# A fused delta-rule attention and two expert layers: the opening put in another order, weight splits on GpSimd, and 18 blank products on TensorE

## Chip, cores and metric

The kernel runs on one NeuronCore of a Trainium2 chip. The metric is the device time of one execution in microseconds, as a median of runs. TensorE (PE) multiplies, VectorE (DVE), ScalarE (ACT) and GpSimd (POOL) work on tiles, and SyncE's queue (SP) issues the transfers.

## What is computed

q, k and v have the shape (4, 8, 768, 48), beta (4, 8, 768); S is 768. The layers' widths are 384, 2048, 384 and 384, 768, 384.

```python
k_n = k / (norm(k) + 1e-6)
for t in range(S):
    y[:, :, t] = einsum('bhd,bhde->bhe', q[:, :, t], state)
    v_old = einsum('bhde,bhd->bhe', state, kt)
    state = state + bt * einsum('bhd,bhe->bhde', kt, vt - v_old)
x = y as (3072, 384)
x = relu(x @ w_in) ** 2 @ w_out
h = maximum(maximum(x @ w1, x @ w2), x @ w3)
out = h @ w_out2
```

## The kernel before

The sequence is cut into 12 chunks of 64 tokens, two to a round, so there are six rounds (`r` or `t`, 0 to 5). A round of attention yields 512 columns of x (128 tokens of 4 batches), with its 384 rows in three tiles of 128 (`KM` = 3). Products of the expert layers use a split of each operand into a high part (`_hi`, rounded) and a low part (`_lo`, the rest): three products for one (`split_product`).

**Steps.** Attention is a chain of steps. `K`: products of keys with keys for a chunk (`K0`, `K1` belong to round 0). ScalarE copies them to `am`, VectorE gathers them by three transposes into `gb` (`gather`). `root`, `norm`: the norms of the keys, on ScalarE and in nine VectorE instructions of which the seventh makes `nmx` and the last `prod`. `inv`: 48 VectorE instructions (`N_INV`), each waiting for the one before, that invert the 32x32 blocks. Then VectorE transposes the result into `tx` (`tct`) and, in three instructions, into `tt` (`ttt`). `X` and `T`: TensorE merges the blocks to 64x64, with copies on VectorE and ScalarE after each. `Q`: keys with queries, masked on VectorE into `mt`. GpSimd scales `bv` by `nmx`. `R`: VectorE subtracts old values from `bv` (from chunk 1 on). `V`: new values, copied by ScalarE to `vr`. `Y`: the result, copied by ScalarE to `y_hi`, its low part on VectorE. `S`: the state, added on VectorE.

**Hand-over.** SP stores `y_hi` and `y_lo` of each chunk to a scratch in HBM (8 DMAs) and, behind the second chunk of a round (`x`), loads x_hi and x_lo, one DMA each, into a single pair of tiles, once the last hidden step of the round before is done. All DMAs are issued by SP, in the order of the plan.

**Expert layer one.** 16 steps `H` (`hidden`, nine products of 128x512 each) and 16 steps `P` (`project`, nine products) for each round, P two steps behind H: H0 to H15 are round 0, H16 begins round 1, H80 round 5. Between H and P, ScalarE does relu, square and `act_hi`, GpSimd `act_lo`. The low parts of the weights are made on VectorE by seven instructions, the steps `lo` 0 to 6: three of `w_in` (128x2048) and four of `w_out` (128x1536), of which `lo` 0 to 2 lie in chain 0 and the rest among round 0's H and P steps.

**Order.** One list, `plan`, gives the order, and each engine walks through it and does its part of each step. `merged` spreads the chain of the next round between two positions of the H and P list. VectorE's order comes out of a small model (`vector_order`), which places the `inv` instructions between the others. The plan opens with

```
K0 K1 root0 Q0 X0 T0 lo0 V0 K2 lo1 Y0 S0 Q1 R1 lo2 K3 root1 V1 Y1 S1 x0
H0 H1 H2 lo3 P0 H3 P1 H4 P2 lo4 H5 P3 H6 P4 H7 lo5 P5 H8 X1 P6 T1 H9 K4 P7 K5 lo6 root2
Q2 H10 R2 P8 V2 H11 Y2 P9 S2 H12 Q3 P10 R3 H13 V3 P11 Y3 H14 S3 P12 H15 P13 P14 P15 x1
```

The banks of PSUM `att` go round in the order of the steps, so that a step waits until the two steps before it are emptied (`BEFORE`, `free_banks`). Between K4 and K5 the keys' tile `ka` has to be loaded anew.

**Expert layer two** (`hidden2`, `project2`) follows, in six rounds of six steps; at a round's end ScalarE copies the four accumulators to `x_out`, and SP stores them with eight DMAs (`output`, `out_store`).

Of the kernel before, what the change touches and what calls it, by code (L numbers as in the profile page):

```python
# [5 lines left out]
F32 = mybir.dt.float32  # L6
# [12 lines left out]
def build(nc, k_t, q_t, k_tok, v_tok, beta_blk, w_in, w_out, w1, w2, w3, w_out2, mask_in, out):  # L19
# [18 lines left out]
    with ExitStack() as ctx:  # L38
# [24 lines left out]
        with ExitStack() as mid:  # L63
# [26 lines left out]
            nmx = ab("nmx", [P, 2, BLK])  # L90

# [14 lines left out]
        QF = 4  # L106
# [27 lines left out]
        ld_x = sem("ld_x")  # L134
# [8 lines left out]
        acc2_p, yo_set, st_out = sem("acc2_p"), sem("yo_set"), sem("st_out")  # L143
# [12 lines left out]
        def chain(r):  # L156
            more = r + 1 < NR
            out = [("X", r), ("T", r)]
            if r:
                out += [("K", 2 * r + 2), ("K", 2 * r + 3), ("root", r + 1)] if more else []  # L160
                for s in (2 * r, 2 * r + 1):
                    out += [("Q", s), ("R", s), ("V", s), ("Y", s), ("S", s)]
                return out
            return out + [("lo", 0), ("V", 0), ("K", 2), ("lo", 1), ("Y", 0), ("S", 0), ("Q", 1), ("R", 1), ("lo", 2),
                          ("K", 3), ("root", 1), ("V", 1), ("Y", 1), ("S", 1)]
# [23 lines left out]
        plan = [("K", 0), ("K", 1), ("root", 0), ("Q", 0)] + chain(0) + [("x", 0)]  # L189
        for t in range(NR):  # L190
            steps = feed(t)
            if t == 0:
                for i, n in ((3, 3), (9, 4), (15, 5), (21, 6)):
                    steps.insert(i, ("lo", n))
            if t + 1 < NR:
                begin, end = (16, 31) if t == 0 else (2, 27)
# [11 lines left out]
        ring = [w for w in plan if w[0] in ON_PE and w not in (("K", 2), ("K", 3))]  # L208
# [3 lines left out]
        BANKS["K", 2] = BANKS["K", 3] = (acc[0], acc[1])  # L212

# [15 lines left out]
        def vector_order():  # L229
            us = {"K": 1.2, "X": 2.4, "T": 2.4, "Q": 1.8, "R": 1.2, "V": 1.2, "S": 1.6, "Y": 2.4, "H": 2.05, "P": 2.05}  # L230
            on_ve = {"X": 1.2, "T": 1.2, "Q": 1.4, "R": 1.1, "S": 1.1, "Y": 1.4, "lo": 2.1, "weights2": 2.3, "split": 1.8}
# [15 lines left out]
            for what, i in plan:  # L247
                if what in us:
# [9 lines left out]
                    pe += us[what] * (2 if i < 2 and what not in "HP" else 1)  # L258
                if what == "root":
                    flush(i, ("gather", 2))  # L260
                    todo += [("norm", i, 0, 3.2)] + inverse_work(i)
                    free["norm", i, 0] = max(pe, ve) + 1.0
# [3 lines left out]
                if what in on_ve:  # L266
# [3 lines left out]
                    if not (what == "R" and i == 0):  # L270
# [20 lines left out]
        def _(sp):  # L291
# [36 lines left out]
            def y_store(s):  # L328
                at = s // 2 * TT_ + s % 2 * NG * P
                for g in range(NG):  # L330
                    for src, dst, done in ((y_hi, yh_v, yh_set), (y_lo, yl_v, yl_set)):
                        sp.wait_ge(done, 2 * s + g + 1)
                        for e in range(2):
# [3 lines left out]
                                         ).then_inc(st_y, 16)  # L337

            def x_load(t):
                sp.wait_ge(st_y, N_ST * 2 * (t + 1))  # L340
                if t:
# [778 lines left out]
```

## Time and profile before

| | |
|---|---|
| runs | 944.28, 949.21, 950.31 us, median 949.21 |
| the profiled execution | 947.5 us, of it the profile's span 945.7 |
| TensorE products | 856.3 us busy, 91% of the span |
| VectorE | 467.0 us, 49% |
| ScalarE | 324.7 us, 34% |
| GpSimd | 157.2 us, 17% |
| mean granted clock of TensorE | 0.977 |

The profile shows one execution. Its times are counted from the start of the span. Busy time of TensorE is that of pipelined products, which overlap. A released wait is named by what came last. The granted clock is the share of 2.4 GHz that the record gives; 0.50 is the level of 1.2 GHz.

### The profile page before, as it was taken

The page shows a single profiled execution, that of the slowest core. Times are in us where ns is not written, and L with a number is a line of the kernel's source. Part 1 is how long each engine was busy: PE and PEld are TensorE (multiplying, and loading weights), DVE is VectorE, ACT ScalarE, POOL GpSimd, SP SyncE. Part 2 cuts the span into 40 slices and gives each one's busy share as a digit, 9 for nine tenths or more (in the row PEclk, how much of TensorE's full clock was granted, in tenths as well). Part 3 has the DMA queues.
Part 4 walks back from the last instruction along what each step waited for, and adds up shares of the span by engine and source line. Part 5 has one row for each costly group of instructions (what it writes and reads, how often), then busy time and mean ns, then how long its engine had stood idle before and what let it go on. Part 6 is the DMA issues. An engine that isn't in the chain of part 4 may idle for free.

```text
span 945.7 us, 22265 instructions
## 1 busy us (share of the span) xinstructions
PE 856.3 (91%) x9916; PEld 716.7 (76%) x9916; DVE 467.0 (49%) x641; ACT 324.7 (34%) x535; POOL 157.2 (17%) x114
## 2 busy tenths in 40 slices
PE   3055598999999999999999999999999999999996
PEld 3054487788877878788878887888888888888885
DVE  5985996884886288538831111213223232323221
ACT  3321243345434443443343345642121212221211
POOL 1000231232332132213222223330000000000000
PEclk9997798999999999999999999999999999999998
DMA  9415301451225132403230218002020202010001
GB/s 285 137 46 146 96 2 43 128 169 35 80 61 167 35 99 73 134 19 103 80 124 19 69 38 320 12 1 100 1 67 1 67 1 53 15 31 3 17 18 33
DMA packets 46384, 69.21 MB, mean 73 GB/s; under 512 B 4560, under 2 KB 29008, under 8 KB 45904
## 3 DMA queue, kind: packets, MB, share of 16 engines
q1 hardware_dynamic: 46288, 67.78, 24.0%
q8 instruction: 78, 1.28, 0.6%
q14 instruction: 18, 0.15, 0.1%
HBM read 48.89 MB, written 18.87 MB: 72 GB/s over the span
## 4 chain that ended last, share of the span: by engine, by line
PE 85%; DVE 6%; DMA 4%; issue 2%; SPq 1%; ACT 1%; POOL 1%; POOLq 0%; ACTq 0%; DVEq 0%
PE att L830 31%; PE hid L830 28%; PE acc L830 25%; DMA x_lo<-x_lo_scratch 2%; DVE gb L619 1%; POOL act_lo L434 1%; SPq L335 1%; DMA ka<-in_k_t 1%; DMA w_raw<-in_w 1%; DVE rw L662 1%; DVE tb L666 1%; DVE rw L691 1%; DMA x_lo_scratch<-y_lo 0%; DVE tt L712 0%; ACT act_hi L450 0%
## 5 line engine op out<-in xcount | busy, mean ns | idle before, releaser
L434 POOL TENSOR_TENSOR act_lo<-act,act_hi 128x512 fp32r<-128x512 f32 x96 | 136.6, 1423 | 383.7 <-ACT act_hi L450 383.7
L450 ACT ACTIVATE act_hi<-act 128x512 fp32r<-128x512 f32 x132 | 83.3, 631 | 247.8 <-DVE act L818 143.7
L830 PE MATMUL hid<-x_hi,w_in_hi 128*128 128x512 f32 x288 | 118.6, 412 | 13.3 <-DMA x_lo<-x_lo_scratch 13.3
L830 PE MATMUL acc<-act_hi,w_out_hi 128*128 128x512 f32 x288 | 117.1, 407 | 1.7 <-POOL act_lo L434 1.1
L830 PE MATMUL hid<-x_lo,w_in_hi 128*128 128x512 f32 x288 | 114.9, 399 | 0.0
L830 PE MATMUL hid<-x_hi,w_in_lo 128*128 128x512 f32 x288 | 114.5, 398 | 0.0
L830 PE MATMUL acc<-act_hi,w_out_lo 128*128 128x512 f32 x288 | 112.5, 391 | 0.0
L830 PE MATMUL acc<-act_lo,w_out_hi 128*128 128x512 f32 x288 | 112.4, 390 | 0.0
L818 DVE TENSOR_TENSOR act<-att,act 128x512 f32<-128x512 f32 x54 | 37.3, 692 | 141.7 <-PE att L830 141.7
L509 ACT ACTIVATE act<-hid 128x512 f32<-128x512 f32 x96 | 57.4, 597 | 140.1 <-PE hid L830 137.5
L830 PEld LDWEIGHTS hid<-x_hi,w_in_hi 128*128 128x128 f32 x288 | 55.5, 193 | 27.7 <-DMA x_lo<-x_lo_scratch 15.2
L830 PEld LDWEIGHTS acc<-act_hi,w_out_hi 128*128 128x128 f32 x288 | 54.0, 187 | 16.8 <-POOL act_lo L434 4.6
L830 PEld LDWEIGHTS hid<-x_hi,w_in_lo 128*128 128x128 f32 x288 | 55.6, 193 | 12.2
L830 PEld LDWEIGHTS hid<-x_lo,w_in_hi 128*128 128x128 f32 x288 | 55.5, 193 | 10.7
L830 PEld LDWEIGHTS acc<-act_hi,w_out_lo 128*128 128x128 f32 x288 | 54.1, 188 | 11.7
L830 PEld LDWEIGHTS acc<-act_lo,w_out_hi 128*128 128x128 f32 x288 | 54.1, 188 | 10.0
L511 ACT ACTIVATE act<-act 128x512 f32<-128x512 f32 x96 | 60.6, 632 | 3.1
L619 DVE STREAM_TRANSPOSE gb<-am 32x1024 f32<-32x1024 f32 (+1 forms) x18 | 35.2, 1955 | 50.0 <-ACT am L450 49.6
L830 PE MATMUL att<-tx,am 32*32 32x32 f32 x768 | 14.7, 199 | 38.6 <-DVE tx L703 38.6
L830 PE MATMUL att<-x_hi,w_lo 128*128 128x512 f32 x126 | 49.2, 391 | 0.0
L830 PE MATMUL att<-x_lo,w_hi 128*128 128x512 f32 x126 | 49.2, 391 | 0.0
L830 PE MATMUL att<-x_hi,w_hi 128*128 128x512 f32 x126 | 49.0, 389 | 0.0
(115 smaller groups left out, 1461.4 us busy)
## 6 DMA issues: line engine op xcount, KB each, us to landing
kb<-in_k_t SPq DMA_DIRECT2D x24, 192.0 KB, 3.3
qb<-in_q_t SPq DMA_DIRECT2D x24, 192.0 KB, 3.4
bv<-in_v_tok SPq DMA_DIRECT2D x12, 384.0 KB, 3.1
kn<-in_k_tok SPq DMA_DIRECT2D x12, 384.0 KB, 3.3
x_hi_scratch<-y_hi SPq DMA_DIRECT2D x48, 96.0 KB, 2.5
x_lo_scratch<-y_lo SPq DMA_DIRECT2D x48, 96.0 KB, 2.2
x_hi<-x_hi_scratch SPq DMA_DIRECT2D x6, 768.0 KB, 4.4
x_lo<-x_lo_scratch SPq DMA_DIRECT2D x6, 768.0 KB, 6.0
```

Of the source, the lines that this page charges most:

```text
L335: sp.dma_start(dst[(e + g) % 2][:, :, at + P * g:at + P * g + P], src[rows, g].bitcast(F32).rearrange("d (n b) t -> d n (b t)", b=NB)).the ...
L434: nc.gpsimd.tensor_tensor(act_lo[:, i % 2, :], act[:, i % 2, :], act_hi[:, i % 2, :].bitcast(F32), ALU.subtract).then_inc(gl_set, 1)
L450: return nc.scalar.activation(dst, src, ACT.Copy, scale=scale)
L509: nc.scalar.activation(r, hid[i % 2][:, :], ACT.Relu).then_inc(relu_set, 1)
L511: nc.scalar.activation(r, r, ACT.Square).then_inc(g_set, 1)
L619: nc.vector.transpose(gb[rows, :].rearrange("p (i j) -> p i j", j=BLK), am[rows, :, cols].rearrange("p u i -> p i u")).then_inc(gb_set, 1)
L662: nc.vector.tensor_tensor(view(rw, KW, 0, (i * i, 2), (i, i), (1, i)), view(tb, GW, 0, (HALF, 2), (BLK, i), (1, i)), view(gb, GW, i * BLK, ...
L666: nc.vector.tensor_reduce(out=view(tb, GW, i, (HALF, 2), (BLK, i)), in_=view(rw, KW, 0, (i * i, 2), (i, i), (1, i)), op=ALU.add, axis=AX_X ...
L691: nc.vector.tensor_tensor(view(rw, KW, 0, *dims), view(tb, GW, HALF + lo, (0, SUB), (1, QR), (BLK, cnt)), view(rw, KW, Z, (SUB, SUB), (0, ...
L818: nc.vector.tensor_tensor(a, hid2[(3 * i + j) % 4][:, :], a, ALU.max).then_inc(max_set, 1)
L830: return nc.tensor.matmul(dst, lhsT, rhs, start=start, stop=stop)
```

## The change

The plan now opens with

```
K0 K1 root0 norm0 Q0 X0 lo0 lo1 lo2 T0 mask0 K2 V0 K3 Y0 S0 Q1 R1 V1 root1 Y1 norm1 S1 x0
H0 H1 H2 P0 H3 P1 H4 P2 H5 P3 H6 P4 H7 P5 H8 P6 H9 P7 X1 H10 K4 P8 T1 H11 K5 P9 root2
Q2 H12 R2 V2 P10 Y2 H13 S2 P11 Q3 H14 R3 P12 V3 H15 Y3 S3 P13 P14 P15 x1
```

and from H16 on it is the old one. VectorE's order of round 0: gather, norm, inverse, `tx`, one transpose of `tt`, X0, two transposes, T0, the mask of Q0, Y0, S0, one transpose of gather 1, Q1, R1, two transposes, Y1, norm 1, S1, inverse 1. In round 1 it does 32 instructions of inverse 2 ahead of S3 (33 before) and 16 behind it.

- The seven low parts of weights go from VectorE to GpSimd, each in four parts: `w_in` behind X0 in the plan, `w_out` behind S0. GpSimd's scaling of `bv` waits for the end of the inverse instead of for `nmx`.
- TensorE multiplies a blank 128x128 tile by itself 8 times at the start, and 10 times ahead of X0, after the last but two instructions of the inverse. Q0, S0 and S1 use the banks `hid`.
- The first x: the `y_lo` of the first two chunks is stored, and its halves of x_lo are loaded, from ScalarE's queue; x_hi is loaded by halves from SP's. The query loads 2 and 3 wait for all of it. H0 waits for these four loads, the twelve parts of `w_in_lo` and S1's addition.
- Later loads of x are six DMAs, by thirds, each awaited by the product that needs it.
- At the end of each round of layer two the accumulators are signalled one by one, and copied by ScalarE (0, 2) and VectorE (1, 3); SP stores each as it is there.

```diff
-            out = [("X", r), ("T", r)]
             if r:
+                out = [("X", r), ("T", r)]
                 out += [("K", 2 * r + 2), ("K", 2 * r + 3), ("root", r + 1)] if more else []
+                if r == 1:
+                    out[1], out[2] = out[2], out[1]
...
-                begin, end = (16, 31) if t == 0 else (2, 27)
+                begin, end = (17, 29) if t == 0 else (2, 27)
...
+            def x_first(j):
+                sp.wait_ge(st_y0[0], N_ST // 2 * (j + 1))
+                cols = slice(NG * P * j, NG * P * j + NG * P)
+                sp.dma_start(x_hi[:, :, cols].bitcast(F32), xh_v[:, :, cols]).then_inc(ld_x0, 16)
...
-                sp.dma_start(x_hi[:, :, :].bitcast(F32), xh_v[:, :, cols]).then_inc(ld_x, 16)
-                sp.dma_start(x_lo[:, :, :].bitcast(F32), xl_v[:, :, cols]).then_inc(ld_x, 16)
+                for k in range(KM):
+                    sp.dma_start(x_hi[:, k, :].bitcast(F32), xh_v[:, k, cols]).then_inc(ld_x[k], 16)
+                    sp.dma_start(x_lo[:, k, :].bitcast(F32), xl_v[:, k, cols]).then_inc(ld_x[k], 16)
...
-                sp.wait_ge(yo_set, t * NSUB + NSUB)
                 for s in range(NSUB):
+                    sp.wait_ge(yo_set[s % 2], NSUB // 2 * t + s // 2 + 1)
...
-                pool.wait_ge(nmx_set, r + 1)
+                pool.wait_ge(inv_step, N_INV * (r + 1))
...
+            def weights(n):
+                src, raw, hi, lo = pieces[n]
+                pool.wait_ge(w_hi_set, n + 1)
+                for part in range(W_PARTS):
...
+                    nc.gpsimd.tensor_tensor(to, a, b.bitcast(F32), ALU.subtract).then_inc(w_lo_set, 1)
...
-                if what == "Q" and i == 0:
-                    scaled_values(0)
-                elif what == "S" and i + 1 < NS:
+                if what == "X":
+                    scaled_values(2 * i)
+                elif what == "S" and i % 2 == 0:
                     scaled_values(i + 1)
+                    if i == 0:
+                        for n in range(KM, NW):
+                            weights(n)
+                elif what == "lo":
+                    weights(i)
...
+            def low_first(s):
+                for g in range(NG):
+                    ae.wait_ge(yl_set, 2 * s + g + 1)
+                    for e in range(2):
+                        nc.scalar.dma_start(yl_v[(e + g) % 2][:, :, at:at + P],
+                                            y_lo[CK * e:CK * e + D, g].bitcast(F32).rearrange("d (n b) t -> d n (b t)", b=NB)
+                                            ).then_inc(st_y0[1], 16)
+                ae.wait_ge(st_y0[1], N_ST // 2 * (s + 1))
+                nc.scalar.dma_start(x_lo[:, :, cols].bitcast(F32), xl_v[:, :, cols]).then_inc(ld_x0, 16)
...
+                elif what == "S" and i < 2:
+                    low_first(i)
...
+            def output(t):
...
+                for s in range(1, NSUB, 2):
+                    ve.wait_ge(acc2_p, NSUB * (NF2 * t + NF2 - 1) + s + 1)
+                    nc.vector.tensor_copy(x_out[:, DM * s:DM * s + DM], acc2[s][:, 0:DM]).then_inc(yo_set[1], 1)
...
                 if i == 0:
-                    pe.wait_ge(w_lo_set, KM)
+                    pe.wait_ge(ld_x0, 64)
+                    pe.wait_ge(w_lo_set, W_PARTS * KM)
+                    pe.wait_ge(s_set, 4)
...
+            def keep_busy(count):
+                for _ in range(count):
+                    mm(acc[2][:, 0:P], blank[:, :], blank[:, :])
+            pe.wait_ge(zeros_set, 1)
+            keep_busy(8)
+            pe.wait_ge(zeros_set, 3)
             for what, i in plan:
+                if what == "X" and i == 0:
+                    pe.wait_ge(inv_step, N_INV - 2)
+                    keep_busy(10)
```

## Rows read from the trace of the kernel before

**Rows 1.** Waits of TensorE: us in total, times, longest us

```profile
PE att L830 <- DVE tx L703: 38.6, 1, 38.6
PE hid L830 <- DMA x_lo<-x_lo_scratch: 13.3, 2, 11.4
```

**Rows 2.** The chain that ended last, 94 to 163 us: start us, us, what

```profile
94.89 2.04 DMA x_lo_scratch<-y_lo
...
105.29 9.18 PE hid L830 x27
114.47 2.04 PE acc L830 x9
...
158.62 4.05 PE hid L830 x9
```

**Rows 3.** Timeline of TensorE, round 1: start us, us, engine, line, tiles

```profile
138.88 2.21 PE L830 MATMUL att<-tx,am 32*32 32x32 f32 x128
...
153.26 1.16 PE L830 MATMUL att<-ka 48*64 48x64 f32 x64 [2.13 <-DMA ka<-in_k_t]
```

**Rows 4.** Stretches of TensorE: from:to, us, busy (count), granted clock, DMA share, GB/s

```profile
159.00:161.00 2.00, 2.00 (x6) 0.50 0.00 0
```

**Rows 5.** The chain that ended last, at the last load of x and at the end

```profile
482.29 8.04 PE hid L830 x27
...
934.66 1.86 PE acc L830 x9
```

**Rows 6.** Timeline of SP's queue at the end

```profile
938.74 4.96 SPq L364 DMA_DIRECT2D out<-x_out  x8
```

**Rows 7.** Timeline of ScalarE and VectorE, opening, and VectorE's `prod` of round 1

```profile
16.89 1.29 DVE L735 TENSOR_TENSOR mt<-att,mask 128x512 f32<-128x512 f32 x2
16.89 0.26 ACT L454 ACTIVATE sq<-gb 128x32 f32<-128x32 f32 x1 [4.79 <-DVE gb L619]
...
19.98 2.52 DVE L643 TENSOR_TENSOR prod<-rdb 128x1024 f32<-128x1024 f32 x1
...
166.71 1.23 DVE L643 TENSOR_TENSOR prod<-rdb 128x1024 f32<-128x1024 f32 x1
```

**Rows 8.** Timeline of the opening, from `tx` to the merges

```profile
51.36 1.91 DVE L703 STREAM_TRANSPOSE tx<-gb 128x1024 f32<-128x1024 f32 x1
...
53.41 3.62 PE L830 MATMUL att<-tx,am 32*32 32x32 f32 x128 [38.57 <-DVE tx L703]
...
61.92 0.68 DVE L727 TENSOR_SCALAR tt<-att 32x512 f32<-32x512 f32 x1 [0.41 <-PE att L830]
```

**Rows 9.** Timeline of the opening, gather of round 1 to norm 1

```profile
78.69 5.73 DVE L619 STREAM_TRANSPOSE gb<-am 128x1024 f32<-128x1024 f32 x3
...
89.57 1.09 ACT L450 ACTIVATE y_hi<-att 112x512 fp32r<-112x512 f32 x2 [4.10 <-PE att L830]
...
99.69 0.17 DVE L626 TENSOR_SCALAR sq<-sq 128x32 f32<-128x32 f32 x1
```

**Rows 10.** DMA issues: tiles, queue, operation, count, KB each, median us to landing

```profile
kn<-in_k_tok SPq DMA_DIRECT2D x12, 384.0 KB, 3.3
```

**Rows 11.** Timeline of GpSimd and VectorE side by side

```profile
111.54 1.29 POOL L434 TENSOR_TENSOR act_lo<-act,act_hi 128x512 fp32r<-128x512 f32 x1 [8.53 <-ACT act_hi L450]
...
190.86 1.48 POOL L428 TENSOR_TENSOR bv<-bv,nmx 128x768 f32<-128x768 f32 x1
...
111.77 1.37 DVE L662 TENSOR_TENSOR rw<-tb,gb 128x288 f32<-128x288 f32 x1
...
191.58 1.29 DVE L760 TENSOR_TENSOR y_lo<-att,y_hi 112x512 fp32r<-112x512 f32 x2 [1.99 <-ACT y_hi L450]
```

**Rows 12.** Timeline of VectorE and TensorE, state addition of S3 to X2

```profile
194.59 1.02 DVE L752 TENSOR_TENSOR st<-att,st 112x384 f32<-112x384 f32 x2 [0.59 <-PE att L830]
...
210.45 2.14 DVE L703 STREAM_TRANSPOSE tx<-gb 128x1024 f32<-128x1024 f32 x1
...
213.93 2.21 PE L830 MATMUL att<-tx,am 32*32 32x32 f32 x128
```

More of the change, by code:

```diff
@@ L90, in build @@
             nmx = ab("nmx", [P, 2, BLK])
+            blank = ab("blank", [P, P])
         with ExitStack() as raw:
@@ L163, in chain @@
                 return out
-            return out + [("lo", 0), ("V", 0), ("K", 2), ("lo", 1), ("Y", 0), ("S", 0), ("Q", 1), ("R", 1), ("lo", 2),
-                          ("K", 3), ("root", 1), ("V", 1), ("Y", 1), ("S", 1)]
+            return [("X", 0), ("lo", 0), ("lo", 1), ("lo", 2), ("T", 0), ("mask", 0), ("K", 2), ("V", 0), ("K", 3), ("Y", 0),
+                    ("S", 0), ("Q", 1), ("R", 1), ("V", 1), ("root", 1), ("Y", 1), ("norm", 1), ("S", 1)]
         def feed(t):
@@ L207, in build @@
         BANKS, BEFORE = {}, {}
-        ring = [w for w in plan if w[0] in ON_PE and w not in (("K", 2), ("K", 3))]
+        ring = [w for w in plan if w[0] in ON_PE and w not in (("Q", 0), ("K", 2), ("K", 3), ("S", 0), ("S", 1))]
         for i, w in enumerate(ring):
@@ L245, in flush @@
                     out.append(todo.pop(0)[:3])
-            for what, i in plan:
+            for w in plan:
+                what, i = w
                 if what in us:
@@ L257, in vector_order @@
                         pe = max(pe, ve)
-                    pe += us[what] * (2 if i < 2 and what not in "HP" else 1)
+                    pe += 2.5 if w == ("X", 0) else us[what] * (2 if i < 2 and what not in "HP" else 1)
                 if what == "root":
                     flush(i, ("gather", 2))
-                    todo += [("norm", i, 0, 3.2)] + inverse_work(i)
-                    free["norm", i, 0] = max(pe, ve) + 1.0
+                    todo += [("norm", i, 0, 3.2)] * (i > 1) + inverse_work(i)
+                    free["norm" if i > 1 else "inv", i, 0] = max(pe, ve) + 1.0
                 elif what == "K" and i % 2 == 1:
@@ L269, in vector_order @@
                     ve = max(ve, pe) + on_ve[what]
-                    if not (what == "R" and i == 0):
+                    if w not in (("R", 0), ("Q", 0)):
                         out.append((what, i, 0))
@@ L330, in y_store @@
                 for g in range(NG):
-                    for src, dst, done in ((y_hi, yh_v, yh_set), (y_lo, yl_v, yl_set)):
+                    for src, dst, done in ((y_hi, yh_v, yh_set), (y_lo, yl_v, yl_set))[:1 if s < 2 else 2]:
                         sp.wait_ge(done, 2 * s + g + 1)
@@ L418, in _ @@
         def _(pool):
-            for buf in (tt[:, :, :], st[:, :, :, :]):
+            for buf in (blank[:, :], tt[:, :, :], st[:, :, :, :]):
                 nc.gpsimd.memset(buf, 0.0).then_inc(zeros_set, 1)
@@ L793, in _ @@
                     merge(i)
-                elif what == "Q":
+                elif what in ("Q", "mask"):
                     query_scores(i)
@@ L801, in _ @@
                     result_low(i)
-                elif what == "lo":
-                    weights(i)
                 elif what == "weights2":
```

104 lines of the change are left out of this document (67 added, 37 removed).

## The prediction

> **What bounds the kernel now.** I read the waits of TensorE first. In 945.7 us its one long wait is the 38.6 us for `tx` [rows 1]: while VectorE inverts the first blocks, TensorE has nothing to do. Next I read the timeline of the opening. Then the chain that ended last, which runs through TensorE from H0 at 105.29 [rows 2] on, so everything ahead of H0 is lost time for that engine, and behind it only gaps count. The gaps are the K5 wait of round 1 with the slow clock behind it [rows 3, 4], the last load of x [rows 5] and the tail behind the last product [rows 6]. Most of the change lies ahead of H0.
>
> **Opening up to the first inverse.** ScalarE's root is ready at 16.89 + 0.26 = 17.15, but VectorE does the mask of Q0 first, 1.29 us from 16.89 [rows 7]. The mask now stands behind T0, so norm 0 starts 0.9 us earlier. `prod` took 2.52 us beside GpSimd's scaling of `bv`, which `nmx` had just released, and 1.23 us in round 1, where GpSimd was not at `bv` [rows 7]. GpSimd now waits for the end of the inverse: 1.3 us gained. `tx`, done at 51.36 + 1.91 = 53.27 [rows 8], comes at 51.1.
>
> **The blank products.** The first 8 run from about 0.9 us, after a memset, and end well before K0's keys land: nothing. The 10 wait for the step before the last reduction of the inverse. The trace has no 128x128 blank. The nearest rows bound it: X0's 128 products of 32x32 in 3.62 us [rows 8], 0.03 us each, and a 128x512 product at the low clock, 0.45 us (9 in 4.05 [rows 2]). So 10 cost 0.3 to 4.5 us, and `tx` is some 4.4 us away: they fit, or overrun by 0.1. I take 4 us, the full-array row being nearer, hidden by VectorE's last reduction, product and transpose. If that cover is gone they cost X0 what they overrun. The granted clock reads 1.00 at X0, yet its 128 products took 3.62 us against 2.21 us for X1 [rows 3, 8]: X0 ran at the 1.2 GHz level. Warm, X0 and T0 save 1.4 us each, but VectorE's line is the limit there: between `tx` and the end of the merges (61.92 + 0.68 = 62.6) it took 9.3 us [rows 8], of which three transposes of 2.1 to 2.2, copies and merges (1.3 and 1.4) are 9.0. So the gain is 0.3 us there, and with the lead of 2.2 us V0 is released at about 60.5. The mask follows (1.3), behind it Y0. TensorE's order is T0, K2, V0, K3, Y0. K2 fills the hole, but K3's keys are only loaded after K2: about 4 us. Warm, K3 runs at 62 to 64; cold, at 65 to 67, and all behind it is 2.5 us later. This is what the blanks are worth.
>
> **From V0 to Y1.** The three splits of `w_in` and one of `w_out` leave VectorE. More matters that ScalarE stood at the root of round 1 behind the gather of 5.73 us from 78.69 [rows 9] before it could copy V1. Now V1 comes ahead of the root, and only two of three transposes lie behind R1. Counting on: Y0 64.2 to 65.4, its `y_lo` to 68, S0 to 69, a transpose (2) and the mask of Q1 (1.3) to 72, R1 on both engines to 74, V1 to 75, its copies to 77, Y1 to 79.5 warm, to 83 cold. I take 80.4. Before, Y1 ended at 89.57, where `y_hi` starts [rows 9].
>
> **From Y1 to H0.** Before, 15.7 us: four pairs of stores in one queue, 2.04 us to land, and 8.36 us from there for the load of all of x [rows 2]. Now the first half of x is loaded long before, and `y_lo` goes out on ScalarE's queue. Copies and subtraction take 2.0, the rest of the issues 1.2, landing 2.1, the last issue 0.5, and the load of 384 KB 3.3 by the row of `kn` [rows 10], up to 4.4 with its twin beside it: 9.1 to 10.2, I take 9.6. ScalarE's issue cost isn't in the trace: between SP's 0.45 us each, taken here, and 2.0, which adds 3 us at most. **H0 at 90.0, 15.3 us earlier** (between 88 and 94). Behind ScalarE's two waits for stores are queued V1's copies, needed only at 75, and H0's relu: neither is held. H0 also waits for S1's addition on VectorE, which stands behind norm 1 and `prod`: 2.0 for `y_lo`, 3.2 for the norm, the 3 us charged below, 1.0 for itself, 9.2 in all, so it is late next: what norm 1 costs above that charge, H0 pays. On SP, `kn`, `kb` and `bv` stand behind the first load of x; they have over 4 us.
>
> **GpSimd's new work.** A 128x512 subtraction took it 1.29 us [rows 11]. Twelve parts of `w_in`: 15.5 us, from 50.6 to 66. Then `bv` 1 (1.5), needed by R1 at 73. Then 16 parts of 128x384 of `w_out`, 1.0 us each in proportion, at most 1.29: 16 to 21 us, so till 84 to 89. P0 needs the first of them and `act_lo` 0, which is queued behind all 16; P0 comes at 90 + 9.2 = 99. So 10 us are left: nothing on the path. What VectorE does beside it matters too. A product of two SBUF tiles took 1.37 us beside `act_lo`, where its longer neighbours take 0.5; but the subtraction from PSUM at 191.58, beside `bv` at 190.86, took its usual 1.29 for two [rows 11]. Between 51 and 66 VectorE has transposes (one input) and ten operations of which one input comes from PSUM: by the row at 191.58 I take nothing; were all ten held like the one at 111.77, 0.9 each, it would be 9 us. The Trainium skill (SBUF — State Buffer, on the shared port pair) says that GpSimd and VectorE exclude each other there only where VectorE has two SBUF inputs or a two-port mode. By that rule, and the trace agrees, the price here is nothing, and the 9 us are out. Norm 1 and `prod`, beside `w_out`, I charge 3 us.
>
> **Round 1.** Inverse 1 took from 99.69 to X1 at 138.88 [rows 3, 9], 39.2 us. It now starts at 82.5: with 4 us more (charge and S1) it is ready by 126. X1 now has 18 steps ahead of it: 9.18 for three and 15 x 2.04 [rows 2] put it at 129.8: 4 us of slack. K5 has two steps and T1 between it and K4, over 6 us; its keys need 4.4: the wait of 2.13 us goes, with the slow stretch behind it (the granted clock 0.50, nine products 4.05 instead of 2.04 [rows 2, 4]). But the chain is laid into 12 steps instead of 15. R2 waits for the mask of Q2 behind a gather (1.3), V2 stands right behind R2 (1.2), S3 right behind Y3 (1.4). In sum S3 ends some 91.4 us behind H0, two steps further on than before (89.2). Then VectorE has 16 instructions of inverse 2 left where it had 15: before, from S3's addition (195.6) to the end of `tx` 17.0 us, and 1.3 more to X2 [rows 12]; now 18.2 and X2 at once. TensorE has only 14.4 us of work there, so the later load of x (H16 waits some 3 us, by thirds) is absorbed. X2 = 90 + 91.4 + 19.3 = 200.7 against 213.93: **13.2 us gained, 2.1 given back.**
>
> **Rounds 2 to 4** keep their order: nothing. **The last load of x** makes H80 wait 13.3 - 11.4 = 1.9 us [rows 1], and then 27 products take 8.04 instead of 6.12, three times 2.04 [rows 2, 5]. By thirds H80 starts without the 1.9 us and the clock should hold: gain 0.5 to 3.5, I take 2.9. **Tail:** SP issues 8 stores in 4.96 us from 938.74 [rows 6]. The first accumulator is ready 0.6 us behind 934.66 (1.86 for three [rows 5]), its copy 0.5 later, so SP starts at 935.8: 2.9 us gained (at least 1, if an issue waits for each copy).
>
> **Sum:** 13.2 + 2.9 + 2.9 = 19.0. Span 945.7 - 19.0 = 926.7; the profiled execution itself took 947.5, so 928.5. The median of the runs is 1.7 above that: **930 us**.
>
> **Rivals.**
> - *The denser chain and the cold clock give more back* (0.20): the waits of 1.2 to 1.4 us at R2, V2 and S3 drop the clock as the one of 2.13 did. That one cost 2.0 us in nine products and 1.3 in the 64 of Q2: 2 to 3.5 us for each fall, two or three falls: 934 to 938. For it: [rows 3, 4]. Against it: the chain before had short waits too and stayed warm.
> - *The blanks do not warm X0, or too early* (0.15): opening as cold as before, 2.5 us: 932 to 933. The change then does less than it says.
> - *The hand-over stays long* (0.10): ScalarE issues slowly or the 1 KB rows of half an x load slowly; H0 at 96: 936. For it: half of x has runs half as long, and ScalarE's issues have no row.
> - *GpSimd becomes the bound, slower than before* (0.04): P0 stands behind 50.6 + 28 parts + 1.5. It is reached from 1.67 us a part on; at 2.33 the whole gain is gone, at 2.7 the kernel is 1% slower, 959. One `act_lo` is 1.29, so it takes twice the row. The Trainium skill (GPSIMD Engine Reference, engine selection) speaks for VectorE in elementwise work, as GpSimd is about twice as slow with two inputs; measured on 128x512 that is already in the 1.29.
> - *Better than forecast* (0.10): the clock holds from the blanks to H0 and through round 1: 3 to 5 us less, 925 to 927.
> - *As forecast* (0.41): 926 to 933.
>
> **The numbers.** The measurement tells about 1% from no change, 9.5 us, so 939.7 is the bound of "faster". The range runs from the best case less the spread of the runs, 921, to the hand-over case with one cold fall on it, 941. Beyond it lie GpSimd's case and some of the sums of two rivals. Faster 0.86, within 1% 0.10, slower 0.04.
>
> **What would show it.** Right: `prod` 0 at 1.2 us, `tx` near 51; X0 in 2.2 to 2.6 us; V1's copies ahead of the root; H0 near 90; GpSimd free of weights before 90; no wait at K5; X2 near 201, released by `tx`; no wait at H80; the first store issued about one microsecond before the last product ends. Wrong: P0 waiting for `w_out_lo` or for `act_lo` 0, 0.50 of the clock between 145 and 190, a load of half of x longer than 5 us.

## The result and the profile after

| | before | after |
|---|---|---|
| median of four runs each | 947.73 us | 936.38 us |
| ratio, 95% interval | | 0.988, 0.9839 to 0.9922 |
| the profiled execution | 947.5 us | 934.0 us |
| its span | 945.7 us | 932.2 us |
| TensorE products | 856.3 us | 859.4 us |
| VectorE, ScalarE, GpSimd | 467.0, 324.7, 157.2 us | 454.0, 319.6, 184.7 us |
| mean granted clock | 0.977 | 0.957 |

The kernel is 1.2% faster (0.8 to 1.6% by the interval). 930 us were forecast, 6.4 us too few, with 921 to 941 as the range. The spans differ by 13.5 us where the sum had 19.0. By the medians the gain is 11.3 us: the profiled execution after is the fastest of its four (934.0 to 937.8), so some 2 us of the 13.5 are spread between executions.

The waits of TensorE (engine, what it waited for, us in total, times, longest us) answer to [rows 1]. "Issue" is idle time that the profile gives no releaser for.

```profile
PE acc L891 <- DVE rw L744: 30.0, 1, 30.0
PE hid L891 <- DMA x_lo<-x_lo_scratch: 13.0, 2, 9.3
PE att L891 <- issue: 10.0, 8, 2.0
```

The long wait for `tx` now ends at the 10 blank products. The two waits for x that are left stand at H0 (9.3) and at H16; the one at H80, 1.9 before, is gone.

The timeline of TensorE in the opening (start us, us, engine, line, tiles, count, and in brackets the idle time before and its releaser) answers to [rows 8]:

```profile
0.99 3.78 PE L891 MATMUL acc<-blank 128*128 128x128 f32 x16 [0.99 <-POOL blank L435]
5.16 1.16 PE L891 MATMUL att<-ka 48*64 48x64 f32 x64 [0.39 <-DMA ka<-in_k_t]
...
45.28 4.28 PE L891 MATMUL acc<-blank 128*128 128x128 f32 x20 [30.00 <-DVE rw L744]
49.89 2.09 PE L891 MATMUL att<-tx,am 32*32 32x32 f32 x121 [0.33 <-DVE tx L756]
53.53 0.42 PE L891 MATMUL att<-tx,am 32*32 32x32 f32 x7 [1.55 <-issue]
...
78.80 0.88 PE L891 MATMUL att<-mt,vr 64*48 64x64 f32 x48
81.72 0.44 PE L891 MATMUL att<-mt,vr 64*48 64x64 f32 x16 [2.05 <-issue]
```

Each 128x128 blank is two records here, and so is every fp32 product of the small steps: the 128 of X0 are 64 products, the 64 of K0 are 32. Counts of small products are counts of records from here on. The first 8 blanks take 3.78 us and end right ahead of K0. The 10 take 4.28 us, and X0 behind them runs its products at the pace of X1 (2.09 us for 121, against 3.62 for 128 before). But 121 records into X0, and 48 records into Y1's second half, TensorE stands still for 1.55 and 2.05 us, in the middle of a step.

The stretch of T0 (from:to, us, busy of five engines, granted clock, DMA share, GB/s) shows the level of 1.2 GHz behind the first of the two:

```profile
53.90:57.50 3.60, 3.59 (x129) 3.48 (x128) 3.46 (x3) 1.18 (x2) 3.60 (x4) 0.50 0.02 5
```

The chain of waits from the hand-over to H0 answers to [rows 2]:

```profile
85.37 3.57 DMA x_lo_scratch<-y_lo
88.96 4.16 DMA x_lo<-x_lo_scratch
93.17 8.12 PE hid L891 x27
```

GpSimd's timeline, then VectorE's, in the opening, answer to [rows 7, 11]:

```profile
49.32 14.79 POOL L454 TENSOR_TENSOR w_in_lo<-w_in_raw,w_in_hi 128x512 fp32r<-128x512 f32 x12
...
67.29 15.35 POOL L454 TENSOR_TENSOR w_out_lo<-w_out_raw,w_out_hi 128x384 fp32r<-128x384 f32 x16
```

```profile
17.68 1.23 DVE L696 TENSOR_TENSOR prod<-rdb 128x1024 f32<-128x1024 f32 x1
...
84.19 0.17 DVE L679 TENSOR_SCALAR sq<-sq 128x32 f32<-128x32 f32 x1
```

GpSimd's row of weights ends at 82.64 and norm 1 begins at 84.19. They miss each other by 1.5 us.

Round 1 and the end of it, TensorE's timeline with two lines of VectorE's (the first three lines answer to [rows 3], the last two to [rows 12]), and a stretch of it, which answers to [rows 4]:

```profile
152.46 1.29 DVE L788 TENSOR_TENSOR mt<-att,mask 128x512 f32<-128x512 f32 x2
153.25 1.15 PE L891 MATMUL att<-st,kb 48*64 48x48 f32 x64 [1.55 <-issue]
155.66 1.96 PE L891 MATMUL att<-bv,tt 64*64 64x48 f32 x64 [1.27 <-DVE bv L796]
...
196.42 0.77 PE L891 MATMUL hid<-x_hi,w_in_hi 128*128 128x512 f32 x1 [3.66 <-DMA x_lo<-x_lo_scratch]
...
202.41 2.13 DVE L756 STREAM_TRANSPOSE tx<-gb 128x1024 f32<-128x1024 f32 x1
...
206.47 2.21 PE L891 MATMUL att<-tx,am 32*32 32x32 f32 x128
```

```profile
155.00:162.00 7.00, 6.33 (x93) 4.95 (x97) 5.40 (x17) 1.01 (x3) 0.00 (x0) 0.52 0.38 116
```

The wait at K5 is gone; waits at R2 and V2 have come, and TensorE is at its level of 1.2 GHz behind them. The one at R2 has no releaser in the profile, but R2 begins right behind the first of the two masks of Q2 (two in 1.29 us from 152.46), which stand behind the gather. `tx` 2 is done at 204.54 and X2 begins 1.9 us later: it does not wait for `tx`. Then SP's queue at the end, which answers to [rows 6]:

```profile
925.21 4.96 SPq L373 DMA_DIRECT2D out<-x_out  x8
```

**Where the 13.5 us come from.** H0 came 12.1 us earlier (105.29 to 93.17). From H0 to X2 it took 113.3 us where it had taken 108.6: 4.7 given back, so X2 gained 7.5. From X2 to H80 2.1 more (268.36 to 266.29), H80's 27 products 1.9 (8.04 to 6.14), and the tail behind the last product 2.65 (8.65 to 6.0). 0.55 was lost between H80's block and the last product.

### The profile page after: what moved, and what is told of

Its sections match the earlier page's. It is cut to its first block, busy times and chain, and to the rows that moved or that the text cites. A ratio compares the mean times of both kernels' runs of the same rounds, so it can differ in the third digit from the quotient of the medians.

```text
span 932.2 us, 22384 instructions
## 1 busy us (share of the span) xinstructions
PE 859.4 (92%) x9952; PEld 719.9 (77%) x9952; DVE 454.0 (49%) x646; ACT 319.6 (34%) x523; POOL 184.7 (20%) x143
## 3 DMA queue, kind: packets, MB, share of 16 engines
q8 instruction: 78, 1.28, 0.6%
## 4 chain that ended last, share of the span: by engine, by line
PE 87%; DVE 5%; DMA 3%; issue 2%; SPq 1%; POOL 1%; ACT 1%; ACTq 0%; POOLq 0%; DVEq 0%
PE att L891 31%; PE hid L891 29%; PE acc L891 27%; DMA x_lo<-x_lo_scratch 1%; POOL act_lo L460 1%; DMA ka<-in_k_t 1%; DVE gb L672 1%; DMA x_lo_scratch<-y_lo 1%; DVE rw L715 1%; DVE tb L719 1%; DVE rw L744 1%; DMA qb<-in_k_t 1%; SPq L339 1%; DVE rw L733 0%; DVE tb L748 0%
## 5 line engine op out<-in xcount | busy, mean ns | idle before, releaser
L460 POOL TENSOR_TENSOR act_lo<-act,act_hi 128x512 fp32r<-128x512 f32 x96 | 133.9, 1396 | 394.3 <-ACT act_hi L481 394.3
L891 PE MATMUL acc<-act_lo,w_out_hi 128*128 128x512 f32 x288 | 113.3, 393 | 0.0
L891 PE MATMUL hid<-x_hi,w_in_lo 128*128 128x512 f32 x288 | 113.3, 393 | 0.0
L891 PE MATMUL att<-w_in_hi,w_lo 128*128 128x512 f32 x117 | 45.8, 392 | 0.0
```

Source lines behind the costliest of these rows:

```text
L460: nc.gpsimd.tensor_tensor(act_lo[:, i % 2, :], act[:, i % 2, :], act_hi[:, i % 2, :].bitcast(F32), ALU.subtract).then_inc(gl_set, 1)
L891: return nc.tensor.matmul(dst, lhsT, rhs, start=start, stop=stop)
```

## The experiments

Each is a change to the kernel after. Spans are those of the profiled execution (932.2 after). Where a ratio is given, it is to the kernel before on the same chip; where none is, one execution was measured. Executions with the same opening differ: H0 came at 93.06 to 96.55 us in the kernel after and in three of its variants that leave the opening as it is, so a difference of 3 us at H0 alone shows no cause.

### Are the blanks worth their 2.5 us?

All 18 are taken out.

```diff
-            keep_busy(8)
...
-                    keep_busy(10)
```

> The changed kernel without any of its 18 blank products; nothing else differs. Theory: the first 8 are worth 1.4 us, because K0 and K1 took 1.16 us each behind them instead of 1.98 and the gather began at 9.64 instead of 11.04; the 10 are worth at most 1 us, because the clock they raised was lost in the gap of 1.55 us inside X0. Expected here: K0 and K1 at 1.98, gather at 11.0, tx done at 51.1, X0 in 3.6 us without a gap inside, H0 between 94 and 96, time 2 us above the changed kernel (938). Rival (the prediction): the first 8 are worth nothing and the 10 are worth 2.5 us: gather would begin at 9.6 as with them, and V0 2 to 3 us later behind tx than in the changed kernel.

935.9 us, ratio 0.9887 (0.9865 to 0.991), span 931.6, H0 at 92.88: no slower than with them, where 938 were expected. The two intervals leave some 4 us open, so the stages have to decide.

```profile
50.84 3.48 PE L891 MATMUL att<-tx,am 32*32 32x32 f32 x123 [36.30 <-DVE tx L756]
...
82.12 1.00 PE L891 MATMUL hid<-vr,kn 64*48 64x48 f32 x19
83.46 1.25 PE L891 MATMUL hid<-vr,kn 64*48 64x48 f32 x45 [0.33 <-issue]
```

X0 is slow again and starts 0.95 us later, as K0 and K1 are slow too (1.99 us each instead of 1.16). But X0 has no gap, and the one of Y1 has moved into S1, where it costs 0.33 us. K2 begins at 57.66 (57.62 with the blanks), K3 at 63.92 (63.41), and Y1 ends at 82.4 (82.2; 83.2 to 85.8 in the three variants with this opening). What the blanks give, they take back in gaps.

### What are the gaps?

The 10 blanks multiply the same in three wide instructions (512, 512 and 256 columns), so in 6 records instead of 20.

```diff
-                    keep_busy(10)
+                    for n in (4, 4, 2):
+                        mm(acc[2][:, 0:P * n], blank[:, :], blank[:, :].rearrange("p (o c) -> p o c", o=1).to_broadcast([P, n, P]))
```

> The 10 narrow blank products (20 pairs of load and product in the trace) are replaced by 3 wide ones over 512, 512 and 256 columns: the same columns, 6 pairs. Theory: the gap of 1.55 us inside X0 (behind its 121st product) is TensorE waiting for its instructions: the trace has one packet of the instruction queue, 16 KB, that starts at 50.9, and 16 KB are 128 pairs of 64-byte instructions; products at the high clock use them up faster than they come. With 14 pairs less ahead of it the same place lies 7 products inside T0, where TensorE waits anyway. Expected: X0 without a gap in 2.2 us, T0 at the high clock if the wait between is short, V0 at about 59.5 instead of 60.8, H0 1 to 1.5 us earlier. Rival: the gap belongs to the work (a bank, an operand, the clock changing level): it stays behind the 121st product whatever lies ahead of it.

```profile
45.47 4.63 PE L891 MATMUL acc<-blank 128*128 128x512 f32 x6 [29.88 <-DVE rw L744]
50.05 2.29 PE L891 MATMUL att<-tx,am 32*32 32x32 f32 x128
52.89 0.28 PE L891 MATMUL att<-tt,tx 32*32 32x32 f32 x6 [0.54 <-DVE tx L772]
54.21 2.99 PE L891 MATMUL att<-tt,tx 32*32 32x32 f32 x104 [1.05 <-issue]
```

933.67 us, 0.9869 (0.9849 to 0.989), span 932.0. X0 has no gap and V0 came at 59.42, as expected, but T0 is slow and H0 came at 93.10: K3 waited 2.25 us for its keys, which are loaded behind K2. With 14 records fewer ahead, the gap left X0's 121st product for T0's 6th (13 on), and Y1's moved from its 48th to its 62nd (14 on). So a gap belongs to a place in TensorE's row of instructions and not to an operand. T0 is also slow in the version below that has all blanks wide, where X0 has no gap (3.50 us, granted clock 0.65), so the gap is not shown to be what drops the clock. The list of DMA queues between 50 and 54 us of the kernel after shows one packet, begun at 50.9:

```profile
q8 instruction: 1, 0.02, 1.8%
```

In the whole profile 78 such packets carry 1.28 MB, so one is 16 KB of instructions. TensorE has 9952 products and as many weight loads in the profile, so 255 to a packet if all 78 are TensorE's. It went on 2.6 us behind the packet's start in X0 (53.53), 2.7 in Y1 (79.0 to 81.72). The same holds in the other runs: at all 24 gaps inside the steps of the opening, in the kernel after and its twelve variants, TensorE went on 2.3 to 2.8 us behind the start of such a packet. The Trainium skill (Advanced Engine Details and Errata, ISA Cache) says that instructions are kept in lines of 16 KB, 256 instructions; the packet's size and the count agree. 128 products with their loads take 2.2 us at the high clock (64 take 1.1), so the row is used up faster than it comes.

Then 14 tiny blanks behind the wide ones, to bring the number of instructions back:

```diff
+                    for _ in range(14):
+                        mm(acc[2][0:BLK, 0:BLK], blank[0:BLK, 0:BLK], blank[0:BLK, 0:BLK])
```

> As the kernel with the wide blank products, with 14 products of 32x32 behind them, so that 20 or more pairs stand ahead of X0 again, while TensorE does the same columns. Theory of the instructions: the gap is back inside X0, near its 121st product. Rival (the gap comes from how long or how warm TensorE was): no gap inside X0, as with the wide ones alone.

```profile
53.10 2.51 PE L891 MATMUL att<-tt,tx 32*32 32x32 f32 x105
55.88 0.85 PE L891 MATMUL att<-tt,tx 32*32 32x32 f32 x23 [0.27 <-issue]
...
81.19 0.99 PE L891 MATMUL att<-mt,vr 64*48 64x64 f32 x27 [0.64 <-issue]
```

935.32 us, span 933.5. A miss: no gap near X0's 121st. A tiny blank too is two records, so 34 stood there instead of 20, and the packet came at 46.4 instead of 50.9. The next places show: three runs with the narrow blanks have a gap behind T0's 119th too, and here it stands behind its 105th, 14 earlier; Y1's is behind its 34th instead of its 48th, 14 earlier. The places hold; whether time is lost there depends on when the packet comes, and what sets that stays open.

### Why was round 1 denser than forecast?

The chain of round 1 begins at place 13 of the steps instead of 17, so it has 16 steps to lie in.

```diff
-                begin, end = (17, 29) if t == 0 else (2, 27)
+                begin, end = (13, 29) if t == 0 else (2, 27)
```

> Round 1's chain is spread from position 13 to 29 of the H and P list instead of 17 to 29: X1 comes four steps earlier. Inverse 1's tx was done at 120.9 and X1 began at 131.8, so VectorE is ready. Theory: the dense chain costs the waits of 1.55 and 1.27 us at R2 and V2 and the slow clock from 154.9 to 161.7 (3.4 us): with more steps between them these go, 4 to 6 us gained by X2, time 931 to 933. Rival: X2 is set by VectorE's inverse 2 and by the load of x behind S3, which stay where they are: less than 1.5 us gained.

```profile
50.96 3.98 PE L891 MATMUL att<-tx,am 32*32 32x32 f32 x128
```

931.99 us, 0.9849 (0.9828 to 0.987), span 930.2. The interval overlaps that of the kernel after, so this reading rests on the stage. This execution's opening was late (H0 96.55, its Y1 gap 2.61 us, and the same ten blanks left X0 at the low clock, 3.98 us), but H0 to X2 took 108.2 us instead of 113.3: 5.1 us. It is more than spread: in the six other runs with the chain begun at place 17 and the GpSimd work not doubled the stretch took 111.5 to 115.7 us, in the three begun at 13 105.0 to 108.2. X1 came 32.5 us behind H0 instead of 38.7 and did not wait for `tx` (which was ready at 120.9 in the kernel after, 11 us ahead of X1). V2's wait and the slow stretch went with it (granted clock 1.00 from 155 to 180); what remained of these was the wait for the mask of Q2, at R2:

```profile
150.51 1.15 PE L891 MATMUL att<-st,kb 48*64 48x48 f32 x64 [1.53 <-issue]
```

### Can the clock be carried over the hand-over?

The version above, with four wide blanks behind S1 and three once the last `y_lo` has landed.

```diff
+                    wide_blanks(4)
+                    pe.wait_ge(st_y0[1], N_ST)
+                    wide_blanks(3)
```

> The kernel with the chain of round 1 begun at 13, and TensorE kept busy between S1 and H0 by blank products of 512 columns: 4 behind S1, 3 more once the last half of y_lo has landed. Theory: H0 to H2 took 8.12 us instead of 6.12 because TensorE had idled 9 us and its clock was at 0.50; if it doesn't idle they take 6.1, and 2.0 us are gained. Expected: H0 to H2 in 6.1 to 6.8 us, time 930.0 against 932.0 with the chain begun at 13 alone. Rival: the blank products run at the low clock (1.85 us each, as the wide ones ahead of X0 did) and overrun the landing of x: H0 later by up to 3 us, time 932 to 934.

```profile
95.39 6.42 PE hid L891 x27
```

927.1 us, 0.9756 (0.9707 to 0.9805), span 925.9. The first 27 products took 6.42 us instead of 8.12 (8.13 in the version above), and H0 to X2 105.1.

Then the opening's 18 narrow blanks are made wide as well: 10 records instead of 36.

```diff
-            keep_busy(8)
+            wide_blanks(2)
...
-                    keep_busy(10)
+                    wide_blanks(2)
+                    keep_busy(1)
```

> As the version that begins the chain at place 13 and adds blank products behind S1 and behind the last y_lo (927.1 us, span 925.9), with all 18 narrow blanks of the opening replaced by wide ones: two of 512 columns for the first 8, two of 512 and one of 128 for the 10. All is computed. If the gaps of TensorE in X0, T0 and Y1 are its instructions arriving late, fewer instructions ahead of them move every gap later in the row: no gap in X0, and the one of 2 to 2.6 us in Y1 falls behind Y1, into the wait for the memory round trip or the blanks there. Then H0 begins at 92 to 94 us (95.4 there) and the time is 924 to 926.5. If the gap in Y1 belongs to what stands in front of Y1 (the copies of V1), it stays, with H0 at 95 to 96 and 926.5 to 928.

```profile
79.35 1.84 PE L891 MATMUL att<-mt,vr 64*48 64x64 f32 x60
...
81.04 0.38 PE L891 MATMUL hid<-vr,kn 64*48 64x48 f32 x8
82.11 1.46 PE L891 MATMUL hid<-vr,kn 64*48 64x48 f32 x55 [0.69 <-issue]
```

923.64 us, 0.9761 (0.9731 to 0.9792), span 921.6, H0 at 91.50. The gap sits behind S1's 9th product: Y1's 48th plus the 26 records left out would be S1's 10th. It costs 0.69 us there instead of 2.06. The ratio doesn't tell the two versions apart; both beat the kernels before and after, with intervals that do not overlap that of the kernel after.

### Loads of x by thirds, the tail, the root

Each undone alone. First, the later loads of x in one piece:

```diff
-                for k in range(KM):
-                    sp.dma_start(x_hi[:, k, :].bitcast(F32), xh_v[:, k, cols]).then_inc(ld_x[k], 16)
+                sp.dma_start(x_hi[:, :, :].bitcast(F32), xh_v[:, :, cols]).then_inc(ld_x[0], 16)
...
-                        pe.wait_ge(ld_x[k], 32 * t)
+                        pe.wait_ge(ld_x[0], 32 * t)
```

> The changed kernel with the loads of x for rounds 1 to 5 in one piece again (two DMAs, all products wait for both). Theory: H80 waits 1.9 us again and 27 products behind it take 8.0 us instead of 6.14, so X2 to the end is 4 us longer; at H16 the wait grows from 3.66 to 5 or more, which shows at X2 as some 1.5 us. Expected span 936 to 938. Rival: the thirds bring nothing because the DMA engines are the limit and the last third lands when the whole would; then H80 still waits near 1.9 us in the changed kernel's own trace less than in this one by under 0.5 us, and the span stays at 932 to 933.

```profile
200.51 0.77 PE L890 MATMUL hid<-x_hi,w_in_hi 128*128 128x512 f32 x1 [6.15 <-DMA x_lo<-x_lo_scratch]
```

```profile
471.61 5.95 DMA x_lo<-x_lo_scratch
```

938.99 us, span 937.2. X2 to H80 took 267.15 (266.29), and H80's 27 products 6.38 (6.14): 1.1 of the 4.0 us that this place had gained. The clock hardly fell, as H80 waited only 0.72 us: the load took 5.95 us and not the 7.6 of the profile before. So one execution gives thirds 1.1 us there, and the rest of the 4.0 is how long the single load was in that profile (it began 260.7 us behind X2, here 261.1). At H16 the load in one piece took 7.67 us instead of 5.82 and the wait was 6.15 us instead of 3.66, as expected; H0 to X2 took 115.4 us instead of 113.3, so up to 2.1 us more may be due to the thirds, though a run with thirds took 115.7. The other 2 us of this run's span lie ahead of H0 (95.13), where the edit touches nothing.

Second, the old end of a round of layer two: ScalarE copies all four accumulators once all are done.

```diff
-                    sp.wait_ge(yo_set[s % 2], NSUB // 2 * t + s // 2 + 1)
+                sp.wait_ge(yo_set[0], NSUB // 2 * (t + 1))
+                sp.wait_ge(yo_set[1], NSUB // 2 * (t + 1))
```

> The changed kernel with ScalarE alone copying all four accumulators at the end of each round of layer two, after the last product, and SP waiting for all four. Theory: the copies and the stores no longer overlap the last products: from the last product to the end 8.7 us instead of 6.0, span 934.5 to 935; rounds 0 to 4 of layer two are unchanged. Rival: the stores queue up behind each other so that nothing is won by starting early: under 1 us of difference.

```profile
928.06 4.96 SPq L374 DMA_DIRECT2D out<-x_out  x8
```

937.1 us, span 935.1. The last product ended at 926.3, within 0.1 us of the kernel after, and SP began at 928.06 instead of 925.21. The tail is 8.8 us instead of 6.0: 2.8 us, where the forecast had 2.9.

Third, on ScalarE alone, root 1 goes ahead of V1's copies again.

```diff
-                    ("S", 0), ("Q", 1), ("R", 1), ("V", 1), ("root", 1), ("Y", 1), ("norm", 1), ("S", 1)]
+                    ("S", 0), ("Q", 1), ("R", 1), ("root", 1), ("V", 1), ("Y", 1), ("norm", 1), ("S", 1)]
```

> As the kernel after, with one place changed in the order of round 0: on ScalarE the root 1 stands ahead of V1's copies again, as before the change (VectorE's order is unchanged). All is computed. By the theory that the opening is as early as V1 and root 1 let it be, V1's copies wait for the root, which waits for the gather of the scores (done about 79.5 us in the kernel after, where V1's copies were at 75.5 to 76.8): Y1 ends 2 to 3 us later, H0 begins at 95.5 to 97 us (93.17), and the span is 934.5 to 936 (932.2). If the exchange is worth nothing, H0 stays at 92.5 to 93.5.

```profile
80.10 0.26 ACT L485 ACTIVATE sq<-gb 128x32 f32<-128x32 f32 x1 [10.73 <-DVE gb L672]
80.26 0.86 ACT L481 ACTIVATE vr<-att 128x384 f32<-128x384 f32 x2
```

936.92 us, span 935.1. V1's copies stand at 80.26 (76.77), H0 at 96.88 (93.17). R1 was 0.9 us later by itself. From the start of V1's products to its copies it is now 3.9 us, where it was 1.3: the exchange of two places is worth 2.6 us there, and 2.8 by H0.

### How far is GpSimd from being the bound?

Every part of the weights is worked twice on GpSimd, first into a spare tile.

```diff
+                    nc.gpsimd.tensor_tensor(x_out[:, TT_ * (spares % KM):TT_ * (spares % KM) + width], a, b.bitcast(F32),
+                                            ALU.subtract).then_inc(spare_set, 1)
```

> The changed kernel with every weight part on GpSimd computed twice (the first of each pair into a spare tile), as if GpSimd needed 2.2 to 2.5 us a part. This prices the rival in which GpSimd becomes the bound. Expected by the prediction's mechanism: the 12 parts of w_in end near 79 instead of 64, bv 1 comes at 80 instead of 66, so R1 and all behind it, H0 too, is 6 to 7 us later (100); the 16 parts of w_out then end at 113, so P0 waits about 5 us more. Span 942 to 946. Rival: GpSimd's work is far from the path and the span grows by less than 2 us.

```profile
90.56 1.29 DVE L822 TENSOR_TENSOR y_lo<-att,y_hi 112x512 fp32r<-112x512 f32 x2 [3.95 <-ACT y_hi L488]
91.77 20.47 DVE L686 TENSOR_SCALAR sq<-sq 128x32 f32<-128x32 f32 x1
```

956.02 us, span 954.2, slower than before (949.63 on that chip), where 942 to 946 were expected. An operation over 32 elements a partition, 0.17 us in the kernel after, held VectorE until GpSimd's row ended at 112.2. S1's addition stands behind it, so H0 came at 116.27. The same with a semaphore wait of each GpSimd part on the one before:

```diff
+                    if spares:
+                        pool.wait_ge(w_lo_set, spares)
...
+                    pool.wait_ge(spare_set, spares + 1)
```

> As the kernel after, but every GpSimd part of w_in and w_out is worked twice (first into a spare tile), as in the run with the doubled parts, and here each part besides waits on a semaphore for the one before it. All is still computed. There the doubled parts ran without a break until 112.2 us, and a TENSOR_SCALAR of VectorE over 32 elements, begun at 91.77, took 20.47 us; H0 began at 116.27. Theory A (VectorE's operation is kept out only while GpSimd instructions follow each other without a wait between): it gets in within 1 to 2 us, norm 1 and the addition of S1 go on as before, H0 begins at 96 to 99 us (the biases 1 still come 6 us late by the longer row of w_in), the span is 936 to 941. Theory B (any work in progress on GpSimd keeps it out): the 20 us stay, H0 at 115 or later, span 953 to 958.

```profile
93.49 0.68 DVE L687 TENSOR_SCALAR sq<-sq 128x32 f32<-128x32 f32 x1
...
100.81 0.83 DVE L723 TENSOR_TENSOR rw<-tb,gb 128x2 f32<-128x2 f32 x1
101.67 0.16 DVE L727 TENSOR_REDUCE tb<-rw 128x2 f32<-128x2 f32 x1
```

```profile
101.44 0.79 PE L899 MATMUL hid<-x_hi,w_in_hi 128*128 128x512 f32 x1 [7.58 <-DMA x_lo<-x_lo_scratch]
123.79 0.77 PE L899 MATMUL acc<-act_hi,w_out_hi 128*128 128x512 f32 x1 [13.25 <-POOL act_lo L468]
```

The 20.47 us became 0.68, and H0 came at 101.44: here VectorE was shut out only while GpSimd's instructions followed each other without a wait. The times of the expectation were a miss (958.79 us, span 957.0). The short two-input operations of the inverse in SBUF now wait for the end of a part (0.83 us where the first takes 0.16; the reductions take their 0.16). GpSimd pays too: three of its parts took 1.85 to 2.09 us instead of 1.00. Longer by this and by its own waits, its row ended at 121.7 us, so P0 waited 13.25 for `act_lo` 0. That is the prediction's rival, GpSimd as the bound; but in the run without waits it was norm 1 that decided, long before P0.

### Is the move of the weights to GpSimd worth anything?

They go back to VectorE as seven single instructions: two behind the mask of Q0, one behind R1, three behind S1's addition, one in round 1. The list of steps grows by these, so the chain of round 1 is laid between places 20 and 33, which are the same steps.

```diff
+            def weights(n):
+                src, raw, hi, lo = pieces[n]
+                ve.wait_ge(w_hi_set, n + 1)
+                nc.vector.tensor_tensor(lo, raw, hi.bitcast(F32), ALU.subtract).then_inc(w_lo_set, 1)
```

> As the kernel after, with the seven low parts of the weights back on VectorE as single instructions (2.29 us for a third of w_in, 1.75 for a quarter of w_out by the kernel before): two thirds of w_in behind the mask of Q0, the third one behind R1, three quarters of w_out behind S1's addition, the last in round 1. GpSimd scales bv alone. All is computed. Theory A (in this order VectorE has idle time for them: 6.0 us ahead of y_lo 0, 3.7 us ahead of y_lo 1, and tx 1 is ready 11 us before X1): H0 stays at 92.5 to 94 us, X1 at 131 to 133, no wait for VectorE at P0, span 931 to 934, ratio within 0.5% of the kernel after: the move to GpSimd is worth nothing here. Theory B (VectorE's line is tight in the opening and in round 1, and the move carries part of the gain): H0 2 us or more later, or X1 waiting for tx 1, span 935 to 941.

```profile
60.79 4.48 DVE L808 TENSOR_TENSOR w_in_lo<-w_in_raw,w_in_hi 128x2048 fp32r<-128x2048 f32 x2
67.37 1.29 DVE L802 TENSOR_TENSOR y_lo<-att,y_hi 112x512 fp32r<-112x512 f32 x2 [2.09 <-ACT y_hi L468]
```

932.89 us, 0.9838 (0.9807 to 0.9869): no slower than with GpSimd. `y_lo` 0 still waited 2.09 us for ScalarE. The profiled execution itself has span 933.9 and H0 at 94.94, 1.8 later; its gap of instructions in Y1 was 3.43 us, 1.4 more. That is within the spread of H0. So the move carries none of the gain here; what this run keeps does: the order, the hand-over by halves and the new end. The hand-over was not undone by itself: that it took 10.9 us instead of 15.7 from Y1 to H0 is read from the two profiles.

## Why the prediction was right and wrong

- **What bounds, and where the gain is.** Right: all but 6 of the 13.5 us come from ahead of X2, and there from H0. The range and the direction held; 930 lies 6.4 us from the median, and several terms were wrong.
- **`prod` and the mask.** Right: `prod` 0 took 1.23 us at 17.68.
- **First 8 blanks "end well before K0's keys land: nothing".** Wrong. They ended 0.4 us ahead of K0 and warmed K0 and K1, 0.8 us each (in the other executions behind the same eight K0 took 1.16 to 1.99 us). The gather began at 9.64 us, and `tx` was done at 49.7 instead of 51.1. Without them (and the 10) it was 50.7.
- **The 10 blanks.** Size right (4 us taken, 4.28 measured), in part by luck: the row it leaned on, a 128x512 product at 0.45 us, is one record, and a blank is two of 0.21. "This is what the blanks are worth", 2.5 us, failed: K3 was to run at 65 to 67 us cold, and without any blanks it ran at 63.92. The missed term is the supply of TensorE's instructions: 1.55 us in X0, with T0 slow behind it (the granted clock 0.50), and 2.05 in Y1. The rival "the blanks do not warm X0" is refuted for the profiled execution, but the run with the chain begun at 13 had it (3.98 us), and in its sum it came true.
- **From V0 to Y1.** V0 came at 60.82 for 60.5, Y1 ended at 82.3 for 80.4. The 1.9 us are Y1's gap. The exchange of root 1 and V1 was the right thing to name: 2.8 us by its own run.
- **Hand-over.** Forecast 9.6 us, measured 10.9 (82.28 to 93.17). The issues took 3.1 for 3.2, but landing took 3.57 and not 2.1, and the half load 4.16 and not 3.3. Both were sized by the fastest row at hand. H0 at 93.2 for 90.0 is 1.9 + 1.3 us late.
- **GpSimd's price.** "10 us are left: nothing on the path" gave the right zero by the wrong cover. P0's `act_lo` 0 came 16.6 us behind the row (82.64 to 99.23), so the cover named was larger still. But what came next was not P0, it was norm 1, 1.5 us behind the row. The charge of 3 us for norm 1 beside `w_out` was not paid, and in the doubled run, where it was beside, the price was the rest of the row. Its threshold of 1.67 us a part falls too: 28 parts have 1.5 us until norm 1, so some 0.05 us more for each brings them together, and with every part worked twice norm 1 was held before P0 came into question.
- **The rule on the shared port** was applied to the transposes and the reads of PSUM, where it held: `y_lo` took 1.29 us in the middle of the doubled row. By the Trainium skill (SBUF — State Buffer, Who interferes with whom) a TENSOR_SCALAR within SBUF can take both ports and has to wait until GpSimd's instruction is done. The run agrees on the kind of operation; but the wait was 20.47 us, a whole row of parts of 1.03, not one.
- **Round 1.** Inverse 1, `tx` 1 (120.9) and the wait at K5 went as said. The waits at R2, V2 and S3 were named, at 1.2 to 1.4 us, and measured 1.55, 1.27 and 1.61. But "2.1 given back" had no clock in it: TensorE was slow for seven microseconds behind them, and H0 to X2 took 113.3 us, not 110.7. S3 ended 92.8 us behind H0 and not 91.4, which is 1.4 of the 2.6. That H16's wait "is absorbed" failed: it waited 3.66 with a load of 5.82 us, at the low clock behind it, and X2 came 1.9 us behind `tx` where it was to begin at once; `tx` itself made up 0.7 on its forecast. The rival "the denser chain and the cold clock give more back" has the mechanism, and the earlier begin, which gave 5.1 us, shows that it is this chain. That 936.4 lies in its 934 to 938 is partly chance: it adds 4 to 8 us for round 1, where 2.6 were measured, and the 3.2 us of H0 fill the rest.
- **H80.** 4.0 us for 2.9, and only 1.1 of it by the thirds in the one execution without them: the excess is luck. The term was sized from one slow load of before.
- **Tail.** 2.65 for 2.9, and by its own run 2.8.

The sum: X2 5.8 us short of the forecast (3.2 at H0, 2.6 behind it), the rest 0.2 better. That makes the 5.5 us of the spans; the other 0.9 of the 6.4 lie between the profiled execution and the median.

## What to carry to other kernels

An operation that is hidden by "x us to spare" needs that number for every engine that shares something with it, not only for the consumer of its result; here the nearest victim stood 1.5 us away and the consumer 16.6. In rows of small products count instructions as well as columns: the 18 narrow blanks brought nothing, while seven wide ones behind S1 took 1.7 us off the first 27 products, and a place where instructions run short cost less once it lay elsewhere (0.69 us instead of 2.06). Spread a chain as widely as its inputs allow: 11 us of slack ahead of X1 were 5 us of time.

## What the runs showed of the hardware

- GpSimd subtractions back to back kept a TENSOR_SCALAR of VectorE on 128x32 out for 20.47 us; with a semaphore wait between them it was 0.68, short two-input operations in SBUF took up to 0.93 us (128x2: 0.83 instead of 0.16), and GpSimd's own parts up to 2.09 us instead of 1.00.
- TensorE stood for 0.3 to 3.4 us at fixed places of its instruction row, each time behind a packet of 16 KB of instructions begun 2.3 to 2.8 us before it went on (24 gaps in thirteen kernels). Removing 14, 26 and 36 records ahead moved the place later by 13 or 14, 25 and 35; adding 14 moved two places earlier by 14 each.
- Sixty-four records of products of 48x64 took 1.16 us behind the first blanks and 1.99 without them in the two profiles compared, and 1.16 to 1.99 behind the same blanks in others. Behind the ten narrow blanks X0 took 2.1 to 2.5 us for 121 to 128 records in all executions but one, which took 3.98 at a granted clock of 0.50.
- The same load of x in one piece ahead of H80 took 7.6 us in one profile and 5.95 in another, a half of x_lo 3.7 to 4.2: one row is not a price.
